# A two-layer MoE after attention on one core: an output tile moved between two products, turned blocks moved in pairs, the gate's normalisation split

## The chip, the core and the metric

One Trainium2 chip, one of its cores. The metric is device time in microseconds for one execution, the median of the runs. The engines are TensorE (PE in the profile, its weight loads PEld), VectorE (DVE), ScalarE (ACT), GpSimd (POOL) and SyncE (SP), which only issues DMAs here. Each executes its own instructions in order; they meet at semaphores.

## The reference

```python
def _attn_ref(q, k, v, n_sink, window):      # 2 x 8 heads, 768 x 64; n_sink 4, window 128
    scores = q @ k.T / sqrt(64), masked to sinks and window; softmax; @ v
def _moe_ref(x, w_in, w_out, g_ln):          # x 1536 x 512, d_ff 1024
    h = x @ w_in
    e = np.exp(h - h.max(-1)); sm = e / (e.sum(-1) + 1e-09)
    solu = h * sm
    ln = (solu - mean) / np.sqrt(var + 1e-06) * g_ln
    return ln @ w_out
def _moe2_ref(x, w_gate, w1, w2):            # 8 experts, all dense
    logits = x @ w_gate
    P = np.exp(logits - logits.max())
    for _ in range(8):
        P /= P.sum(1, keepdims=True) + 1e-09
        P /= P.sum(0, keepdims=True) + 1e-09
        P *= N / E
    for e in range(E):
        out += P[:, e:e + 1] * (np.maximum(x @ w1[e], 0.0) @ w2[e])
```

## The kernel before

Every matrix product of the two MLPs is made of three matmuls in fp32r: each operand is split into a rounded high part and the low rest, and high x high, high x low and low x high are summed (`three`, L728 to L730).

**First MLP.** 12 token tiles T. TensorE computes a tile's h in two halves of 512 columns, 12 matmuls each (`h1_half`). The SoLU of a tile goes back and forth: VectorE takes the maximum (L1250), ScalarE the exponential (L1020), VectorE the reciprocal and the product with h (L1253 to L1258) and the negated mean (L1262), ScalarE squares for the variance (L1025), GpSimd finishes the norm (L530 to L536). When three tiles are through, TensorE turns their eight blocks of 128 columns (L778); ScalarE rounds a turned block (`round_ln`, L1031) and VectorE writes its rest (`rest_ln`, L1268). Turned blocks use two PSUM banks in turn, so turn n waits for the rest of block n - 2. Tiles 4, 5, 7, 8, 10 and 11 carry four turns each, two after each half. ScalarE and VectorE do the four roundings and rests of such a tile before the SoLU of that tile. After tiles 8 and 11 follow output products (`wout`).

**Second MLP.** Expert e has four stages u = 4e .. 4e + 3, each for a quarter of d_ff; 32 stages in all, 0 to 3 written out, 4 to 27 in a loop on each engine, 28 to 31 written out. A stage computes its hidden block with a Strassen-Winograd scheme in two halves s: seven products each (`PRODUCT`, `product`), of six matmuls of 384 columns. The order is in `PRODUCTS`; a half is 1, 2, then 6, 7, 5 (`middle_sums`), then 3, 4 (`close_sums`). Products 1, 6, 5 and 3 add up in one PSUM bank, and ScalarE copies its partial sums V1, U2 and W to SBUF in between (`copy_part`, L1111): V1 after 1, U2 after 6, W after 5. Product 5 waits for the copy of U2, product 3 for that of W. VectorE forms C11, C22 and C21 (`sum_c`, L1402), ScalarE rectifies and rounds them (`relu`, L1123 to L1126), GpSimd subtracts for the low part (`rest_hidden`, L610), VectorE does so for C12 (L1408). Then come twelve output tiles E0 to E11 (`expert_out`), six matmuls of 512 columns each, which VectorE adds to `acc` (L1422, L1424, L1426). E0 stands between product 5 and product 3 of the second half and waits for the low part of C21's first block; products 1 and 2 of the next stage stand before E10. In stages 0 to 3 the outputs use two PSUM banks in turn, later three; the bank thus spared serves the gate.

**The gate** is computed in stages 0 to 3, its steps placed by two tables, `GATE_PE` and `GATE_DVE`: (stage, T) names what an engine does after output tile T. The logits are 40 matmuls of 384 columns (L914). Each of the eight Sinkhorn iterations is a small matmul that sums over tokens (L940), then, on VectorE, `divide_cols` (L1346 to L1352) and `divide_rows` of the next iteration (L1338 to L1341), one after the other. All their operands but the matmul's result are in SBUF. In the same stages GpSimd splits the next stage's weights (`split_w1`, L582 and L588).

Of the kernel before, what the change touches and what calls it, by code (L numbers as in the profile page):

```python
# [60 lines left out]
def solu_moe(nc: bass.Bass, n_sink, window, qT, kT, v, w_in, w_out, g_ln, w_gate, w_exp, out):  # L61
# [5 lines left out]
    with ExitStack() as ctx:  # L67
        def sb(name, shape, dt=F32, scope=ctx):
            return scope.enter_context(nc.sbuf_tensor(name, shape, dt))
# [32 lines left out]
        parts = sb("parts", [P, NT, 2 * EXPERTS])  # L102
        gate = sb("gate", [P, NT, EXPERTS])
        gate_now = sb("gate_now", [P, NT])
        rows = sb("rows", [P, 2, NT])
        cols = sb("cols", [P, 2, EXPERTS])
        top = sb("top", [P, 4])
        stat = sb("stat", [P, 8, NT])
        sb("to_line", [P, 24])
        NMAX, ESUM, DEN, INV, MSUM, NMU, VSUM, RSTD = range(8)  # L110


# [203 lines left out]
        def o_index(b, c):  # L316
            return DC * b + c
# [12 lines left out]
        def nth(table, u, key):  # L330

            return len(table) * u + (table.index(key) + 1)
# [9 lines left out]
        def b_bank(s):  # L342
            return bank(2 + s)[:, 0:BLK]
# [7 lines left out]
        def y_bank(u, T):  # L351
# [2 lines left out]

        GATE_PE = {(0, 1): "logits", (0, 4): "turn", (0, 7): "row", (0, 10): "spread",
                   (1, 1): 0, (1, 5): 1, (1, 9): 2, (2, 1): 3, (2, 5): 4, (2, 9): 5, (3, 1): 6, (3, 5): 7}
        GATE_DVE = {(0, 2): "logT", (0, 5): "gate", (0, 8): "negate", (0, 11): "top", (1, "g"): "rows",
                    (1, 2): 0, (1, 6): 1, (1, 10): 2, (2, 2): 3, (2, 6): 4, (2, 10): 5, (3, 2): 6, (3, 6): 7}  # L360

        block = ctx.enter_context(nc.Block())

# [281 lines left out]
        def _(pe):  # L645
# [210 lines left out]
                    pe.wait_ge(c_summed, nth(SUMS, u - 1, (C11, 1)))  # L856
                product(u, uu, 2, s, c_bank(), True)

            def middle_sums(u, uu, s):

                if first(u):
                    pe.wait_ge(t_lo, 8 * s + 8)
                pe.wait_ge(part_copied, nth(PARTS, u, (V1, s)))
                if not first(u):
                    pe.wait_ge(c_summed, nth(SUMS, u - 1, (C21, s)))
                product(u, uu, 6, s, a_bank(s), False)
                product(u, uu, 7, s, b_bank(s), True)
                pe.wait_ge(part_copied, nth(PARTS, u, (U2, s)))
                product(u, uu, 5, s, a_bank(s), False)

# [29 lines left out]

            def gate_logits():
                pe.wait_ge(wg_ready, 2)
                ops = []
                for b in range(NB):
                    s = b // 2
                    for c in range(2):
                        if b % 2 == 0:
                            ops += [(b, s, c, B11, c), (b, s, 2 + c, B21, c)]
                        else:
                            ops += [(b, s, c, B11, c), (b, s, c, T1, c), (b, s, 2 + c, B22, c)]  # L910
                for n, (b, s, c, m, k) in enumerate(ops):
                    w = wg[:, c, WG_AT - 32 * b:WG_AT - 32 * b + P]
                    for part in range(2):
                        last = pe.matmul(bank(GATE_BANK)[:, 0:BLK], w, xc(s, m, part, k),  # L914
                                         start=(n, part) == (0, 0), stop=(n, part) == (len(ops) - 1, 1))
                last.then_inc(logits_full, 1)
# [27 lines left out]
            def unit(u, uu, last=False):  # L944
                gated = isinstance(u, int) and u < 4
                middle_sums(u, uu, 0)
                open_sums(u, uu, 1)
                close_sums(u, uu, 0)
                middle_sums(u, uu, 1)
                expert_out(u, 0)  # L950
                close_sums(u, uu, 1)
                for T in range(1, NT):
                    if T == NT - 2 and not last:
                        open_sums(u + 1, uu + 1, 0)
                    expert_out(u, T)
                    if gated:
                        gate_step((uu, T))
# [12 lines left out]
        def _(act):  # L970
# [86 lines left out]
            def turned(b, f, n):  # L1057
                for k in range(f, f + n):
                    round_ln(b, k)

            def tile(T):
                exp_h(T)
                square(T)

            back(PAIRS, 0)
            exp_h(0)
# [3 lines left out]
            round_x(PAIRS - 1)  # L1070
            tile(2)
            tile(3)
            for T, b, f in ((4, 0, 0), (5, 0, 4), (6, 0, 8), (7, 1, 0), (8, 1, 4)):
                if f < FC:
                    turned(b, f, 4)
                tile(T)
            for c in range(DC):
                round_b(0, c)
            tile(9)
            for T, f in ((10, 0), (11, 4)):  # L1080
                turned(2, f, 4)
                tile(T)
            for c in range(DC):
                round_b(1, c)
# [91 lines left out]
        def _(dve):  # L1176
# [68 lines left out]

            def solu(T):
                dve.wait_ge(h1_full, T + 1)
                dve.tensor_reduce(stat[:, NMAX, T:T + 1], bank(2 * (T % 2), 2), AX.X, ALU.max,  # L1250
                                  negate=True).then_inc(nmax_ready, 1)
                dve.wait_ge(e_done, T + 1)
                dve.tensor_scalar(stat[:, DEN, T:T + 1], stat[:, ESUM, T:T + 1], EPS, None,  # L1253
                                  ALU.add).then_inc(ln_link, 1)
                dve.wait_ge(ln_link, 2 * T + 1)
                dve.reciprocal(stat[:, INV, T:T + 1], stat[:, DEN, T:T + 1]).then_inc(ln_link, 1)
                dve.wait_ge(ln_link, 2 * T + 2)
                dve.scalar_tensor_tensor(out=ln_tile(T), in0=bank(2 * (T % 2), 2),  # L1258
                                         scalar=stat[:, INV, T:T + 1], in1=ln_tile(T), op0=ALU.mult,
                                         op1=ALU.mult, accum_out=stat[:, MSUM, T:T + 1]).then_inc(solu_done, 1)  # L1260
                dve.wait_ge(solu_done, T + 1)
                dve.tensor_scalar(stat[:, NMU, T:T + 1], stat[:, MSUM, T:T + 1], -1.0 / FF, None,  # L1262
                                  ALU.mult).then_inc(nmu_ready, 1)

            def rest_ln(b, f):
                n = FC * b + f
# [37 lines left out]
            rest_x(PAIRS - 1)  # L1304
            solu(2)
            solu(3)
            for T, b, f in ((4, 0, 0), (5, 0, 4), (6, 0, 8), (7, 1, 0), (8, 1, 4)):
                if f < FC:
                    turned(b, f, 4)
                solu(T)  # L1310
            for c in range(DC):
                rest_b(0, c)
            solu(9)
            for T, f in ((10, 0), (11, 4)):
                turned(2, f, 4)
                solu(T)
            for c in range(DC):
                rest_b(1, c)
# [15 lines left out]
            def by_tile(a, n=NT):  # L1334
                return a.unsqueeze(2).to_broadcast([P, n, EXPERTS])

            def divide_rows():
                link(dve.tensor_reduce(rows[:, 0, :], gate[:, :, :], AX.X, ALU.add))  # L1338
                link(dve.tensor_scalar(rows[:, 0, :], rows[:, 0, :], EPS, None, ALU.add))
                link(dve.reciprocal(rows[:, 1, :], rows[:, 0, :]))  # L1340
                dve.tensor_tensor(gate[:, :, :], gate[:, :, :], by_tile(rows[:, 1, :]),  # L1341
                                  ALU.mult).then_inc(rows_done, 1)

            def divide_cols(it):
                dve.wait_ge(cols_full, it + 1)
                link(dve.tensor_reduce(cols[:, 0, :],  # L1346
                                       bank(GATE_BANK)[:, 0:NT * EXPERTS].rearrange("p (t e) -> p e t", e=EXPERTS),
                                       AX.X, ALU.add))

                link(dve.tensor_scalar(cols[:, 0, :], cols[:, 0, :], EPS, EXPERTS / TOK, ALU.add, ALU.mult))  # L1350
                link(dve.reciprocal(cols[:, 1, :], cols[:, 0, :]))
                link(dve.tensor_tensor(gate[:, :, :], gate[:, :, :],  # L1352
                                       cols[:, 1, :].unsqueeze(1).to_broadcast([P, NT, EXPERTS]), ALU.mult))

            def gate_step(at):
                step = GATE_DVE.get(at)
# [11 lines left out]
                elif step == "negate":  # L1368
                    dve.wait_ge(top_row, 1)
                    dve.tensor_reduce(top[0:1, 1:2], bank(GATE_BANK)[0:1, 0:P], AX.X, ALU.max,  # L1370
                                      negate=True).then_inc(top_neg, 1)
                elif step == "top":
                    dve.wait_ge(top_all, 1)
                    dve.tensor_copy(top[:, 2:3], bank(GATE_BANK)[:, 0:1]).then_inc(top_ready, 1)
                elif step == "rows":
                    dve.wait_ge(gate_exp, 1)
                    divide_rows()
                elif step is not None:
                    divide_cols(step)
                    if step < SINKHORN - 1:  # L1380
                        divide_rows()
                    else:
                        dve.sem_inc(gate_ready, 1)

            def sum_c(u, m, s):
# [107 lines left out]
```

## Time and profile before

| | |
|---|---|
| median of 3 runs | 1325.92 us (1325.79 to 1326.11) |
| profiled execution | 1328.56 us, its span 1326.8 us |
| mean granted TensorE clock | 0.993 |
| TensorE busy, matmuls / weight loads | 1263.4 / 1101.4 us, 6462 each |
| VectorE, ScalarE, GpSimd busy | 612.0, 436.1, 710.9 us |
| DMA | 53.17 MB, mean 40 GB/s |

A busy time is the union of an engine's instructions. Matmuls overlap: one of 384 columns is recorded with about 0.33 us though the next starts some 0.17 us later, so starts are read, not lengths. The idle time in brackets is that before the instruction; the engine named behind it is the releaser. 1.00 of the granted clock is 2.4 GHz, 0.50 is 1.2 GHz.

### The profile page before, as it was taken

The numbers are of one execution on the slowest core, as the hardware profiler recorded it, in microseconds if no ns is written. First come the engines' busy times: TensorE is split into PE (matmuls) and PEld (weight loads), VectorE is DVE, ScalarE is ACT, GpSimd is POOL, SyncE is SP. The second block draws the span as 40 slices with busy tenths as digits, with TensorE's granted clock in tenths as the row PEclk, the third lists the DMA queues.
The fourth block names the chain that finished last, engine by engine and source line by source line (L and its number), as shares of the span: only waits on it lengthen the run. The fifth ranks groups of instructions, "written<-read, shape, count | busy, mean of one in ns | idle before, by whom it ended". The sixth has DMA issues, their size and how long they took to land. (4 is left out here: it accounts for less than half of the span.)

```text
span 1326.8 us, 18930 instructions
## 1 busy us (share of the span) xinstructions
PE 1263.4 (95%) x6462; PEld 1101.4 (83%) x6462; DVE 612.0 (46%) x1171; ACT 436.1 (33%) x999; POOL 710.9 (54%) x768
## 2 busy tenths in 40 slices
PE   6888999999889999999999999999999999999998
PEld 3556787988777888888888888888888888888887
DVE  4886544333655444444444444444444444444444
ACT  4664443341123423222333232232222222222232
POOL 4553221574445555666555556665566666555552
PEclk9999999999999999999999999999999999999999
DMA  6661000011011111100111001110010111111102
GB/s 153 155 146 45 1 0 1 1 48 32 17 32 33 32 33 33 32 32 32 32 40 38 32 32 32 32 32 32 32 32 32 32 32 32 34 40 37 33 16 95
DMA packets 62607, 53.17 MB, mean 40 GB/s; under 512 B 9824, under 2 KB 49760, under 8 KB 62560
## 3 DMA queue, kind: packets, MB, share of 16 engines
q1 hardware_dynamic: 62560, 52.57, 13.7%
q8 instruction: 27, 0.44, 0.1%
q14 instruction: 20, 0.16, 0.0%
HBM read 49.40 MB, written 3.15 MB: 40 GB/s over the span
## 5 line engine op out<-in xcount | busy, mean ns | idle before, releaser
L610 POOL TENSOR_TENSOR ring<-sums,ring 128x384 fp32r<-128x384 f32 x192 | 194.4, 1013 | 426.0 <-ACT sums L1126 425.6
L1426 DVE SCALAR_TENSOR_TENSOR acc<-ps,gate_now,acc 128x512 f32<-128x512 f32 x336 | 252.3, 751 | 203.0 <-PE ps L730 203.0
L728 PE MATMUL ps<-ring 128*128 128x512 f32 x768 | 302.2, 393 | 10.8 <-DVE acc L1424 9.9
L730 PE MATMUL ps<-ring 128*128 128x512 f32 x768 | 302.1, 393 | 0.0
L729 PE MATMUL ps<-ring 128*128 128x512 f32 x768 | 302.1, 393 | 0.0
L1111 ACT ACTIVATE sums<-ps 128x384 f32<-128x384 f32 x192 | 93.7, 488 | 546.5 <-PE ps L730 546.4
L1402 DVE TENSOR_TENSOR sums<-ps,sums 128x384 f32<-128x384 f32 x192 | 106.7, 556 | 275.7 <-ACT sums L1111 171.4
L728 PEld LDWEIGHTS ps<-ring 128*128 128x128 f32 x768 | 145.3, 189 | 40.8 <-DVE acc L1424 9.8
L730 PEld LDWEIGHTS ps<-ring 128*128 128x128 f32 x768 | 145.1, 189 | 30.7
L729 PEld LDWEIGHTS ps<-ring 128*128 128x128 f32 x768 | 145.2, 189 | 27.4
L728 PE MATMUL ps<-xw,ring 128*128 128x384 f32 x448 | 152.0, 339 | 8.8 <-ACT sums L1111 8.7
L728 PE MATMUL ps<-xw,w_b 128*128 128x384 f32 x448 | 151.8, 339 | 6.7 <-ACT sums L1111 6.7
L1125 ACT ACTIVATE ring<-sums 128x384 fp32r<-128x384 f32 x192 | 100.7, 525 | 152.3 <-DVE sums L1402 152.3
L730 PE MATMUL ps<-xw,ring 128*128 128x384 f32 x448 | 150.2, 335 | 0.0
L730 PE MATMUL ps<-xw,w_b 128*128 128x384 f32 x448 | 150.1, 335 | 0.0
L729 PE MATMUL ps<-xw,ring 128*128 128x384 f32 x448 | 150.1, 335 | 0.0
L729 PE MATMUL ps<-xw,w_b 128*128 128x384 f32 x448 | 150.0, 335 | 0.0
L1126 ACT ACTIVATE sums<-sums 128x384 f32<-128x384 f32 x192 | 97.9, 510 | 0.0
L728 PEld LDWEIGHTS ps<-xw,ring 128*128 128x128 f32 x448 | 84.1, 188 | 16.4 <-ACT sums L1111 14.2
L728 PEld LDWEIGHTS ps<-xw,w_b 128*128 128x128 f32 x448 | 84.1, 188 | 13.7 <-ACT sums L1111 11.8
L729 PEld LDWEIGHTS ps<-xw,w_b 128*128 128x128 f32 x448 | 84.1, 188 | 2.0
L729 PEld LDWEIGHTS ps<-xw,ring 128*128 128x128 f32 x448 | 84.1, 188 | 1.9
(140 smaller groups left out, 1744.7 us busy)
## 6 DMA issues: line engine op xcount, KB each, us to landing
w_in<-w_exp SPq DMA_DIRECT2D x64, 256.0 KB, 3.2
w_raw<-w_exp SPq DMA_DIRECT2D x64, 128.0 KB, 2.8
w_raw<-w_exp SPq DMA_DIRECT2D x32, 256.0 KB, 3.2
q_sb<-qT SPq DMA_DIRECT2D x16, 192.0 KB, 4.0
k_sb<-kT SPq DMA_DIRECT2D x16, 192.0 KB, 4.1
v_sb<-v SPq DMA_DIRECT2D x16, 192.0 KB
out<-acc SPq DMA_DIRECT2D x12, 256.0 KB, 2.0
k_sb<-kT SPq DMA_DIRECT2D x16, 128.0 KB, 3.8
```

The source lines that it names most:

```text
L610: pool.tensor_tensor(h_at(1, i, b * BLK, BLK), c_sum(m), h_at(0, i, b * BLK, BLK).bitcast(F32), ALU.subtract).then_inc(h_lo_pool, 1)
L728: pe.matmul(o, ws[0], xs[0], start=first, stop=False, skip_group_check=True)
L729: pe.matmul(o, ws[0], xs[1], start=False, stop=False, skip_group_check=True)
L730: return pe.matmul(o, ws[1], xs[0], start=False, stop=last, skip_group_check=True)
L1111: act.activation(part_sum(m, s), a_bank(s), ACT.Copy).then_inc(part_copied, 1)
L1125: act.activation(h_at(0, i, b * BLK, BLK), c_sum(m), ACT.Relu)
L1126: act.activation(c_sum(m), c_sum(m), ACT.Relu).then_inc(h_hi_out, 1)
L1402: dve.tensor_tensor(c_sum(m), at, part_sum(part, s), ALU.add).then_inc(c_summed, 1)
L1426: dve.scalar_tensor_tensor(out=acc[:, T, :], in0=y_bank(u, T), scalar=gate_now[:, T:T + 1], in1=acc[:, T, :], op0=ALU.mult, op1=ALU.add).t ...
```

## The change

1. `middle_sums` of a stage's second half issues E0 after product 7 and before product 5, no longer after product 5. In stage 0 the gate's logits are issued there too, before E0, behind a wait for the last output block of the first MLP.
2. The gate's other steps of stage 0 move one tile forward on both engines. In stages 1 to 3 `divide_cols` comes after one output tile and `divide_rows` after the next; their row and column sums and reciprocals lie in the gate's PSUM bank in place of SBUF tensors.
3. In the first MLP ScalarE rounds the first pair of tile T + 1 after the exponential of tile T and the second pair after its square; VectorE writes the rests of the second pair of tile T after its maximum of T and those of the first pair of tile T + 1 after the negated mean of T.

```diff
-        rows = sb("rows", [P, 2, NT])
-        cols = sb("cols", [P, 2, EXPERTS])
...
-        GATE_PE = {(0, 1): "logits", (0, 4): "turn", (0, 7): "row", (0, 10): "spread",
+        GATE_PE = {(0, 0): "logits", (0, 3): "turn", (0, 6): "row", (0, 9): "spread",
                    (1, 1): 0, (1, 5): 1, (1, 9): 2, (2, 1): 3, (2, 5): 4, (2, 9): 5, (3, 1): 6, (3, 5): 7}
-        GATE_DVE = {(0, 2): "logT", (0, 5): "gate", (0, 8): "negate", (0, 11): "top", (1, "g"): "rows",
-                    (1, 2): 0, (1, 6): 1, (1, 10): 2, (2, 2): 3, (2, 6): 4, (2, 10): 5, (3, 2): 6, (3, 6): 7}
+        GATE_DVE = {(0, 1): "logT", (0, 4): "gate", (0, 7): "negate", (0, 10): "top", (1, "g"): "rows",
+                    (1, 2): (0, "c"), (1, 3): (0, "r"), (1, 6): (1, "c"), (1, 7): (1, "r"),
...
+                    (3, 2): (6, "c"), (3, 3): (6, "r"), (3, 6): (7, "c")}
...
-            def middle_sums(u, uu, s):
+            def middle_sums(u, uu, s, between=None):
...
                 product(u, uu, 7, s, b_bank(s), True)
+                if between is not None:
+                    if isinstance(u, int) and u < 4:
+                        gate_step((uu, 0))
+                    expert_out(u, between)
                 pe.wait_ge(part_copied, nth(PARTS, u, (U2, s)))
                 product(u, uu, 5, s, a_bank(s), False)
...
             def gate_logits():
                 pe.wait_ge(wg_ready, 2)
+                pe.wait_ge(o_out, o_index(NB, 0))
...
-                middle_sums(u, uu, 1)
-                expert_out(u, 0)
+                middle_sums(u, uu, 1, 0)
                 close_sums(u, uu, 1)
...
+            TURNED = {4: (0, 0), 5: (0, 4), 7: (1, 0), 8: (1, 4), 10: (2, 0), 11: (2, 4)}
+            def turned_pair(T, pair):
+                if T in TURNED:
+                    b, f = TURNED[T]
+                    turned(b, f + 2 * pair, 2)
             def tile(T):                       # ScalarE
                 exp_h(T)
+                turned_pair(T + 1, 0)
                 square(T)
+                turned_pair(T + 1, 1)
...
             def solu(T):                       # VectorE
                 dve.tensor_reduce(stat[:, NMAX, T:T + 1], ...)
+                turned_pair(T, 1)
                 dve.wait_ge(e_done, T + 1)
...
                 dve.tensor_scalar(stat[:, NMU, T:T + 1], ...)
+                turned_pair(T + 1, 0)
...
+            row_sum, row_inv = [bank(GATE_BANK)[:, a:a + NT] for a in (2 * P, 2 * P + 16)]
+            col_sum, col_inv = [bank(GATE_BANK)[:, a:a + EXPERTS] for a in (2 * P + 32, 2 * P + 48)]
             def divide_rows():
-                link(dve.tensor_reduce(rows[:, 0, :], gate[:, :, :], AX.X, ALU.add))
+                link(dve.tensor_reduce(row_sum, gate[:, :, :], AX.X, ALU.add))
...
+                elif step is not None and step[1] == "r":
+                    divide_rows()
                 elif step is not None:
-                    divide_cols(step)
-                    if step < SINKHORN - 1:
-                        divide_rows()
-                    else:
+                    divide_cols(step[0])
+                    if step[0] == SINKHORN - 1:
                         dve.sem_inc(gate_ready, 1)
```

## Rows read from the trace of the kernel before

**Rows 1.** Span and mean granted TensorE clock of the core.

```profile
core 0: 1326.8 us, clock 0.993
```

**Rows 2.** Waits, whole run: waiter <- releaser: us in total, times, longest.

```profile
PEld ps L728 <- ACT sums L1111: 26.0, 33, 1.6
...
PE ps L728 <- DVE acc L1424: 9.9, 5, 2.9
```

**Rows 3.** Timeline, TensorE, one loop stage: start us, length us, engine, line, operation.

```profile
730.78 0.33 PE L728 MATMUL ps<-xw,w_b 128*128 128x384 f32 x1
...
731.94 0.44 PE L728 MATMUL ps<-xw,w_b 128*128 128x384 f32 x1 [0.47 <-ACT sums L1111]
...
733.09 0.39 PE L728 MATMUL ps<-ring 128*128 128x512 f32 x1
...
734.48 0.33 PE L728 MATMUL ps<-xw,w_b 128*128 128x384 f32 x1
```

**Rows 4.** Timeline, the same stretch, ScalarE and GpSimd.

```profile
731.42 0.47 ACT L1111 ACTIVATE sums<-ps 128x384 f32<-128x384 f32 x1
...
733.29 0.49 ACT L1111 ACTIVATE sums<-ps 128x384 f32<-128x384 f32 x1 [1.40 <-PE ps L730]
...
731.59 1.00 POOL L610 TENSOR_TENSOR ring<-sums,ring 128x384 fp32r<-128x384 f32 x1 [1.38 <-ACT sums L1126]
```

**Rows 5.** Timeline, stage 0, TensorE and GpSimd.

```profile
288.94 0.33 PE L728 MATMUL ps<-xw,ring 128*128 128x384 f32 x1
...
290.88 0.44 PE L728 MATMUL ps<-xw,ring 128*128 128x384 f32 x1 [1.26 <-ACT sums L1111]
...
293.05 0.47 PE L728 MATMUL ps<-ring 128*128 128x512 f32 x1 [0.85 <-POOL ring L610]
...
298.00 2.27 PE L914 MATMUL ps<-xw,wg 128*128 128x384 f32 x12
...
305.02 0.39 PE L728 MATMUL ps<-ring 128*128 128x512 f32 x1
...
289.97 2.93 POOL L610 TENSOR_TENSOR ring<-sums,ring 128x384 fp32r<-128x384 f32 x3
```

**Rows 6.** Timeline, TensorE, a gate stage: idle before, in brackets, with its releaser.

```profile
353.23 0.47 PE L728 MATMUL ps<-ring 128*128 128x512 f32 x1 [0.67 <-DVE acc L1424]
```

**Rows 7.** Timeline, VectorE, the same gate stage.

```profile
342.45 0.69 DVE L1339 TENSOR_SCALAR rows<-rows 128x12 f32<-128x12 f32 x1
...
350.45 0.25 DVE L1346 TENSOR_REDUCE cols<-ps 128x8 f32<-128x96 f32 x1
...
351.76 0.17 DVE L1339 TENSOR_SCALAR rows<-rows 128x12 f32<-128x12 f32 x1
...
352.40 1.28 DVE L1424 TENSOR_TENSOR acc<-ps,acc 128x512 f32<-128x512 f32 x2
```

**Rows 8.** Stretches: length, busy of PE PEld DVE ACT POOL, PEclk, DMA.

```profile
178.60:182.03 3.43, 1.43 (x7) 0.89 (x6) 1.62 (x5) 2.18 (x4) 1.05 (x3) 1.00 0.00 0
182.03:185.44 3.41, 3.41 (x14) 3.30 (x14) 2.39 (x4) 1.16 (x2) 0.90 (x1) 0.50 0.00 0
287.84:294.67 6.83, 4.72 (x24) 3.85 (x23) 1.58 (x3) 3.33 (x8) 6.83 (x8) 1.00 0.24 77
```

**Rows 9.** First MLP: TensorE's turns grouped (120 to 330 us), then timeline.

```profile
L778 PE MATMUL ps<-ident,acc 128*128 128x128 f32 x96 | 15.8, 291 | 7.8 <-DVE ring L1268 7.1 <-POOL acc L536 0.7
...
159.24 1.07 PE L778 MATMUL ps<-ident,acc 128*128 128x128 f32 x6 [1.84 <-DVE ring L1268]
...
152.44 1.21 DVE L1250 TENSOR_REDUCE stat<-ps 128x1 f32<-128x1024 f32 x1
...
161.50 1.21 DVE L1250 TENSOR_REDUCE stat<-ps 128x1 f32<-128x1024 f32 x1
...
156.82 1.15 ACT L1025 ACTIVATE squares<-acc,stat 128x1024 bf16<-128x1024 f32 x1 [1.93 <-DVE stat L1262]
...
157.97 1.03 ACT L1031 ACTIVATE ring<-ps,g_col 128x384 fp32r<-128x384 f32 x2
```

More of the change, by code:

```diff
@@ L104, in solu_moe @@
         gate_now = sb("gate_now", [P, NT])
-        rows = sb("rows", [P, 2, NT])
-        cols = sb("cols", [P, 2, EXPERTS])
         top = sb("top", [P, 4])
         stat = sb("stat", [P, 8, NT])
-        sb("to_line", [P, 24])
+        sb("to_line", [P, 32])
         NMAX, ESUM, DEN, INV, MSUM, NMU, VSUM, RSTD = range(8)
@@ L1072, in _ @@
             tile(3)
-            for T, b, f in ((4, 0, 0), (5, 0, 4), (6, 0, 8), (7, 1, 0), (8, 1, 4)):
-                if f < FC:
-                    turned(b, f, 4)
+            for T in range(4, 9):
                 tile(T)
@@ L1078, in _ @@
                 round_b(0, c)
-            tile(9)
-            for T, f in ((10, 0), (11, 4)):
-                turned(2, f, 4)
+            for T in range(9, NT):
                 tile(T)
@@ L1244, in _, with turned_pair @@
             copy_pT(PAIRS - 1, 1, 1)
+            TURNED = {4: (0, 0), 5: (0, 4), 7: (1, 0), 8: (1, 4), 10: (2, 0), 11: (2, 4)}
+            def turned_pair(T, pair):
+                if T in TURNED:
+                    b, f = TURNED[T]
+                    turned(b, f + 2 * pair, 2)
             def solu(T):
@@ L1306, in _ @@
             solu(3)
-            for T, b, f in ((4, 0, 0), (5, 0, 4), (6, 0, 8), (7, 1, 0), (8, 1, 4)):
-                if f < FC:
-                    turned(b, f, 4)
+            for T in range(4, 9):
                 solu(T)
@@ L1312, in _ @@
                 rest_b(0, c)
-            solu(9)
-            for T, f in ((10, 0), (11, 4)):
-                turned(2, f, 4)
+            for T in range(9, NT):
                 solu(T)
@@ L1335, in by_tile @@
                 return a.unsqueeze(2).to_broadcast([P, n, EXPERTS])
+            row_sum, row_inv = [bank(GATE_BANK)[:, a:a + NT] for a in (2 * P, 2 * P + 16)]
+            col_sum, col_inv = [bank(GATE_BANK)[:, a:a + EXPERTS] for a in (2 * P + 32, 2 * P + 48)]
             def divide_rows():
-                link(dve.tensor_reduce(rows[:, 0, :], gate[:, :, :], AX.X, ALU.add))
-                link(dve.tensor_scalar(rows[:, 0, :], rows[:, 0, :], EPS, None, ALU.add))
-                link(dve.reciprocal(rows[:, 1, :], rows[:, 0, :]))
-                dve.tensor_tensor(gate[:, :, :], gate[:, :, :], by_tile(rows[:, 1, :]),
+                link(dve.tensor_reduce(row_sum, gate[:, :, :], AX.X, ALU.add))
+                link(dve.tensor_scalar(row_sum, row_sum, EPS, None, ALU.add))
+                link(dve.reciprocal(row_inv, row_sum))
+                dve.tensor_tensor(gate[:, :, :], gate[:, :, :], by_tile(row_inv),
                                   ALU.mult).then_inc(rows_done, 1)
@@ L1345, in divide_cols @@
                 dve.wait_ge(cols_full, it + 1)
-                link(dve.tensor_reduce(cols[:, 0, :],
+                link(dve.tensor_reduce(col_sum,
                                        bank(GATE_BANK)[:, 0:NT * EXPERTS].rearrange("p (t e) -> p e t", e=EXPERTS),
                                        AX.X, ALU.add))
-                link(dve.tensor_scalar(cols[:, 0, :], cols[:, 0, :], EPS, EXPERTS / TOK, ALU.add, ALU.mult))
-                link(dve.reciprocal(cols[:, 1, :], cols[:, 0, :]))
+                link(dve.tensor_scalar(col_sum, col_sum, EPS, EXPERTS / TOK, ALU.add, ALU.mult))
+                link(dve.reciprocal(col_inv, col_sum))
                 link(dve.tensor_tensor(gate[:, :, :], gate[:, :, :],
-                                       cols[:, 1, :].unsqueeze(1).to_broadcast([P, NT, EXPERTS]), ALU.mult))
+                                       col_inv.unsqueeze(1).to_broadcast([P, NT, EXPERTS]), ALU.mult))
             def gate_step(at):
```

2 rows, old and new, of the table GATE_DVE are left out of this document.

## The prediction, made before the changed kernel ran

> **What bounds the kernel now.** The first view is the page's first section: TensorE is busy for 1263.4 of 1326.8 us, no other engine for more than 711, and the chain that ended last is TensorE all the way. So only TensorE's own time counts: its instructions, its gaps, and the stretches at half clock. The next view is the mean granted clock, 0.993 [rows 1]. The missing 0.007 of 1326.8 us is about 9 us, which at half clock is 18 us of stretch; a single fall lasts 3.41 us [rows 8], so there are five. Each costs half of 3.41, 1.7 us. The third view, the list of waits, says where TensorE stands: once in each stage of the second MLP for a copy by ScalarE (33 waits), five times for VectorE's adds, 9.9 us in all [rows 2], and six times in the first MLP for the turned blocks, 7.8 us [rows 9]. The timeline then gives the lateness of each. The change touches all of these, so it has to be summed place by place.
>
> **Part 1: the first output tile (E0) between products 7 and 5.** One stage inside the loop, second half [rows 3]. A product is six matmuls of 384 columns. Forty such matmuls in the gate take 298.00 to 305.02, 7.02 us, so one is 0.1755 us and a product 1.05 us [rows 5]. The last three of product 7 begin at 730.78, so TensorE is through with it at 731.31. Product 5 begins at 731.94: lateness 0.63 us, shown as 0.47 of idle, because ScalarE's copy of U2 starts only at 731.42 and TensorE goes on 0.52 after that start [rows 4]. Product 5 takes 733.09 - 731.94 = 1.15, 0.10 more than an unwaited one. E0 takes 734.48 - 733.09 = 1.39. ScalarE's copy of W starts at 733.29, 0.20 after product 5 is issued, and lies wholly under E0; product 3, which needs it, starts at 734.48 unwaited.
>
> After the change the order is 7, E0, 5, 3.
> - E0 needs the low half of C21's first block, the fourth subtraction of GpSimd (L610). That one starts at 731.59 and takes 1.00 [rows 4]. From the three of stage 0, which end at 289.97 + 2.93 = 292.90, to E0 at 293.05 are 0.15 us [rows 5]. So E0 can start at 731.59 + 1.00 + 0.15 = 732.74, 1.43 us after product 7 is through. Before, E0 came at 733.09 and had the operand just 0.35 us early.
> - E0 after a wait: 1.39 + 0.10 = 1.49. The copy of U2 is done under it, so product 5 follows at once, 1.05.
> - Product 3 needs the copy of W, and nothing is left above that copy: 0.20 until it starts, 0.52 until TensorE goes on, 0.72 of lateness and 0.10 for the restart.
>
> Sum: 731.31 + 1.43 + 1.49 + 1.05 + 0.72 + 0.10 = 736.10 against 734.48, that is 1.62 us later; I take 1.6. One wait of 0.63 has been turned into two, 1.43 and 0.72. The producers don't move: the C21 chain (VectorE's sum, ScalarE's two rectifications, GpSimd) hangs on products 3 and 4 of the first half, which come before the changed place, and its order on the engines is as before. What stands behind E0's wait on TensorE is the rest of the stage, so the lateness goes into the end in full; what follows (E1 to E11, 15 us) has its operands in time in the trace and shifts with it. There are 31 such stages: 31 x 1.6 = **+49.6**. Bounds for a stage: below, E0's wait is no dearer than the one removed (0.63), price 0.8; above, the weight load sees 0.79 of idle for each such wait (26.0 in 33, [rows 2]) where the matmul sees 0.47, and if the second new wait shows that 0.32 as well, 1.9. 1.6 is nearest to the rows, as each producer is timed in this very stage.
>
> **Part 2: stage 0.** Here the forty gate matmuls now lie between product 7 and E0, and they cover both producers. Before: product 7 is through at 288.94 + 0.53 = 289.47, E0 starts at 293.05 and takes 1.49, so product 3 starts at 294.54: 5.07, and 7.02 for the gate later, 12.1. After: 7.02 + 1.39 + 1.05 + 0.72 + 0.10 = 10.3. **-1.8.** The added wait, for the last x half (VectorE), is for work done some 10 us before. What follows of the gate, each step moved one tile forward on both engines, keeps its distances: nothing.
>
> **Part 3: Sinkhorn in two parts.** With two output banks, tile T + 2 waits for the add of tile T. Count from the issue end of tile T: its add runs from 0.20 to 0.84 (two adds are 1.28). A step takes 350.45 to 352.40, 1.95 us [rows 7]; unsplit, add T + 1 starts at 2.79 and TensorE goes on 0.83 after (353.23 - 352.40, [rows 6, 7]) at 3.62 where 2.78 was due. That is the idle of 0.67. Of the five waits, three are of 2.85 (9.9 less the two short ones, over three; the longest is 2.9): there VectorE's small instructions are stretched, a tensor_scalar over 12 numbers taking 0.69 instead of 0.17 [rows 7], while GpSimd splits weights. Split: columns to 1.82, add T + 1 to 2.46, rows to 3.43, add T + 2 releases the bank at 4.26 where 4.17 is due. 0.09 for each of eight steps, 0.7 us at most. Removed: 9.9 + 5 x 0.26 (0.16 that the idle does not show, 0.10 of restart) = 11.2, and the three clock falls behind the long waits, 5.1. **-15.6.**
>
> This rests on the row and column sums in PSUM no longer being stretched, which no row of before shows for such tiny operands. Bounds: nothing stretched, -16.3; or the two multiplications still lose, like the row above, 0.52 each. Then the columns end at 2.34, add T + 1 lets go at 3.17 (0.4 late), rows end at 4.47 and add T + 2 lets go at 5.30, 0.7 late: 1.1 in each of three places, **-12**. The Trainium skill (SBUF — State Buffer, "Who interferes with whom") says that VectorE contends with GpSimd only in a two-port mode or with two SBUF inputs, and that the loser waits for the whole instruction. By that rule the gate tile beside a PSUM operand waits for nobody, the sum is the -15.6; the 0.69 against 0.17 agrees with it, as both operands were in SBUF.
>
> **Part 4: the first MLP.** Between two SoLUs with turned blocks lie 161.50 - 152.44 = 9.06 us on VectorE [rows 9]: the SoLU to the end of its square at 157.97, 5.53, then four roundings and rests, 3.53, and nothing of one under the other. TensorE waits 1.84 for that at 159.24. In the new order ScalarE rounds a pair in the 1.93 us in which it waits for VectorE before the square (two take 1.03), VectorE does the rests under the square (1.15), and the other pair goes under the next maximum (1.21) and exponential. The chain falls to about 5.5 + 0.5, below TensorE's two halves and four turns (24 matmuls at 1.39/6 = 5.6 and 1.2 or more), so TensorE becomes the bound here. Removed: 7.8 in six waits, 0.16 each that idle doesn't show, 0.25 each for the slower restart of a turned pair, 10.3; two clock falls, 3.4. I leave 0.3 for the last wait, **-13.4**. Bounds: 0 if pairs block one another, -13.7.
>
> **Sum.** +49.6 - 1.8 - 15.6 - 13.4 = **+18.8**. The profiled execution took 1328.56 us (span 1326.8 and 1.8 around it), 2.6 above the median of the runs, 1325.92; I carry the difference over: 1344.7 us.
>
> **The rivals.**
> - The clock falls in every stage or in many. For: the fall at 182.03 came after 1.43 of 3.43 us busy [rows 8]. Against: stage 0 has two waits, 1.26 and 0.85, in 287.84 to 294.67, 4.72 of 6.83 us busy, at a clock of 1.00 throughout [rows 8], and the new pair (1.27 and 0.56 of shown idle) is smaller together. A fall in half of the stages adds 15 x 1.7: 1370. The Trainium skill (TensorE: Matmul & The Clock Gate, "A second HAM failure mode: psum-queue depth-cycling") tells of short pauses between groups of matmuls that alone make the clock swing; rows 8 show two pauses a stage without it.
> - Not slower. C21's low half is there when E0 is due, because GpSimd's end in the profile is rough and its operand is really free near 731.9. Then the stage's price is 0.8, the sum 24.8 - 30.8 = -6, 1320. It decides from 1.0 us a stage down (30.8/31). For: only the end of GpSimd's instruction is uncertain. Against: it can't start before ScalarE's second rectification is out, and 0.5 us of its 1.00 would have to be unreal.
> - The first MLP gains nothing: the pairs are waited for inside the SoLU and lengthen the chain that they were to leave. 1344.7 + 13.4 = 1358. Against: each pair (1.03) is shorter than the pause it is put in (1.93).
>
> **Numbers.** Forecast 0.68; clock 0.10 (1370); not slower 0.07 (1320); no gain in the first MLP 0.10 (1358); 0.05 for a mixture that ends within 0.2% or near. A measurement of this kernel tells 0.2% (2.7 us) from no change. The likeliest one's own range, from 1.5 to 1.8 us a stage and -12 for the gate: 1341 to 1354. The range for all: 1334 to 1358. Slower 0.91, same 0.02, faster 0.07.
>
> **What would show it.** In a loop stage TensorE has two waits, one at E0's first matmul released by GpSimd's L610, about 1.3 of shown idle, one at product 3 released by ScalarE's L1111, about 0.55; the stage is 1.6 us longer. In the first MLP and the gate stages the six and the five waits are gone or below 0.3, and the clock's mean is near 1.00. A wait for GpSimd below 0.8, or a new column of half clock between 440 and 1300, would make the prediction wrong.

## The result and the profile after

The changed kernel takes **1350.63 us** (median of 4 runs, 1350.31 to 1352.34) against 1326.01 for the kernel before, run beside it: ratio 1.0184, 95% interval 1.0167 to 1.0202. That is +24.6 us; the forecast was +18.8 (1344.7, range 1334 to 1358). The profiled execution took 1350.35 us, span 1348.5, mean clock 0.997.

The list of TensorE's waits in the changed kernel (compare [rows 2]; line 729 is the first matmul of a group of three, 611 GpSimd's subtraction, 1121 ScalarE's copy):

```profile
PE ps L729 <- POOL ring L611: 32.6, 24, 1.4
PE ps L729 <- ACT sums L1121: 19.1, 33, 0.7
...
PE ps L729 <- issue: 6.7, 7, 1.0
PE ps L729 <- DVE acc L1440: 0.2, 1, 0.2
```

The 9.9 us for VectorE's adds are down to 0.2, and the waits for turned blocks are absent. New are 24 waits of 1.36 us, one in each loop stage, and 7 of 0.96 in the written-out ones (the same place, put down to nobody). The waits for ScalarE's copy are 33 again, but nearly all are for another copy: W, not U2. The timeline of a loop stage shows both (compare [rows 3] and [rows 4]):

```profile
720.54 0.33 PE L729 MATMUL ps<-xw,w_b 128*128 128x384 f32 x1
...
722.58 0.49 PE L729 MATMUL ps<-ring 128*128 128x512 f32 x1 [1.35 <-POOL ring L611]
...
724.07 0.34 PE L729 MATMUL ps<-xw,w_b 128*128 128x384 f32 x1
...
725.86 0.44 PE L729 MATMUL ps<-xw,w_b 128*128 128x384 f32 x1 [0.58 <-ACT sums L1121]
...
721.18 0.47 ACT L1121 ACTIVATE sums<-ps 128x384 f32<-128x384 f32 x1
...
725.32 0.49 ACT L1121 ACTIVATE sums<-ps 128x384 f32<-128x384 f32 x1 [3.67 <-PE ps L731]
...
721.35 0.99 POOL L611 TENSOR_TENSOR ring<-sums,ring 128x384 fp32r<-128x384 f32 x1 [1.38 <-ACT sums L1136]
```

Read it from the top: 720.54 is the last third of product 7, 722.58 is E0, 724.07 product 5, 725.86 product 3. The copy of U2 at 721.18 is now under E0's wait and costs nothing; the copy of W at 725.32 has nothing above it. From E0 of one loop stage to that of the next (722.58 to 756.10) are 33.52 us; before, the same kind of distance was 31.8.

In three stretches of the changed kernel (length, busy time of the engines, granted clock) the first MLP has no gap on TensorE, and the clock never falls in the second (compare [rows 8, 9]; the clock is the last but two of the numbers):

```profile
140.00:190.00 50.00, 50.00 (x266) 44.30 (x265) 29.57 (x59) 25.04 (x45) 13.56 (x21) 1.00 0.00 1
190.00:232.00 42.00, 42.00 (x231) 38.83 (x230) 19.70 (x39) 17.64 (x33) 12.16 (x15) 1.00 0.00 1
440.00:1320.00 880.00, 830.86 (x4107) 739.25 (x4106) 348.23 (x531) 240.19 (x528) 492.42 (x499) 1.00 0.10 31
```

The only fall ahead of the last microsecond is one of 6.83 us at 16.8 us, in the attention part, where the profile of the kernel before had none; it explains the mean clock of 0.997. It lies ahead of every changed place, and just behind it, at 25.1 us, the changed kernel is 0.75 us ahead.

In the gate's first step VectorE's small instructions keep their length while GpSimd splits weights (the split runs from 326.06 to 332.37), where [rows 7] had one at 0.69. The last row, from stage 0, is the one addition or multiplication of the gate with both inputs still in SBUF. It was stretched, to 1.07 us; in the kernel before, where no split ran beside it, it took 0.26:

```profile
327.30 0.17 DVE L1368 TENSOR_SCALAR ps<-ps 128x8 f32<-128x8 f32 x1
...
329.43 0.25 DVE L1359 TENSOR_TENSOR gate<-gate,ps 128x96 f32<-128x96 f32 x1
...
326.06 1.85 POOL L583 TENSOR_SCALAR ring<-w_raw 128x896 fp32r<-128x896 f32 x2
...
327.87 4.50 POOL L589 TENSOR_TENSOR ring<-w_raw,ring 128x448 fp32r<-128x448 f32 x4
...
295.67 1.07 DVE L1383 TENSOR_TENSOR gate<-parts 128x96 f32<-128x96 f32 x1
```

Where the time went, by points that both timelines have. The columns are the start in the kernel before, the start in the changed one, and the difference that has piled up until then:

| point on TensorE | before | after | piled up |
|---|---|---|---|
| first turned block | 145.88 | 145.14 | -0.7 |
| after the second group of turns and the product behind it | 229.10 | 215.14 | -14.0 |
| product 3 of stage 0 (before: 294.51, the logits of 7.02 still to come) | 301.5 | 286.46 | -15.1 |
| product 3 of stage 4 | 448.09 | 423.97 | -24.1 |
| product 3 of stage 27, end of the loop | 1179.98 | 1195.49 | +15.5 |
| product 3 of stage 31 | 1306.30 | 1328.00 | +21.7 |

### The profile page after: what moved, and what is told of

Same layout as the page of the kernel before. It is cut to its first block, busy times and chain, and to the rows that moved or that the text cites. A ratio compares the mean times of both kernels' runs of the same rounds, so it can differ in the third digit from the quotient of the medians.

```text
span 1348.5 us, 18938 instructions
## 1 busy us (share of the span) xinstructions
PE 1260.0 (93%) x6462; PEld 1096.1 (81%) x6462; DVE 596.4 (44%) x1171; ACT 431.4 (32%) x999; POOL 710.5 (53%) x768
## 4 chain that ended last, share of the span: by engine, by line
PE 71%; POOL 13%; issue 9%; ACT 2%; DVE 2%; SPq 1%; POOLq 0%; DMA 0%; DVEq 0%
PE ps L729 23%; PE ps L731 22%; PE ps L730 22%; POOL ring L611 6%; POOL ring L603 5%; POOL ring L599 2%; ACT sums L1121 1%; ACT probs L979 1%; PE ps L658 1%; PE ps L676 1%; PE ps L779 1%; DVE probs L1210 1%; PE ps L701 1%; POOL probs L492 1%; PE ps L920 1%
## 5 line engine op out<-in xcount | busy, mean ns | idle before, releaser
L729 PEld LDWEIGHTS ps<-xw,ring 128*128 128x128 f32 x448 | 84.1, 188 | 17.3 <-ACT sums L1121 14.2
L729 PEld LDWEIGHTS ps<-xw,w_b 128*128 128x128 f32 x448 | 84.1, 188 | 16.3 <-ACT sums L1121 14.4
```

The lines of the kernel that those rows point to most:

```text
L729: pe.matmul(o, ws[0], xs[0], start=first, stop=False, skip_group_check=True)
```

## The experiments

Each ran in 4 executions beside 7 of the kernel before, whose median was 1327.95 us with the first batch (tile put back, move alone and both swaps) and 1326.58 with the second (the other four). The changed kernel's own 1350.63 was measured beside 1326.01. So a comparison across these batches is uncertain by the 1 to 2 us that their bases differ.

| kernel | us | ratio to before (95%) | difference |
|---|---|---|---|
| tile put back | 1297.61 | 0.9775 (0.9759, 0.9791) | -30.3 |
| move alone | 1380.86 | 1.0394 (1.0377, 1.0411) | +52.9 |
| swap, tile put back | 1283.19 | 0.9666 (0.9650, 0.9682) | -44.8 |
| swap, tile moved | 1336.03 | 1.0060 (1.0044, 1.0077) | +8.1 |
| sums in SBUF, tile put back | 1301.67 | 0.9800 (0.9778, 0.9823) | -24.9 |
| tile after product 3 | 1350.50 | 1.0176 (1.0148, 1.0204) | +23.9 |
| pairs alone | 1316.44 | 0.9916 (0.9891, 0.9941) | -10.1 |
| swap, ring put back | 1282.19 | 0.9657 (0.9634, 0.9681) | -44.4 |

**The tile put back.**

```diff
                 if between is not None:
                     if isinstance(u, int) and u < 4:
                         gate_step((uu, 0))
-                    expert_out(u, between)
                 pe.wait_ge(part_copied, nth(PARTS, u, (U2, s)))
                 product(u, uu, 5, s, a_bank(s), False)
+                if between is not None:
+                    expert_out(u, between)
```

> The changed kernel with the first output tile put back behind product 5; the gate's logits stay between products 7 and 5 of stage 0, and the pairs and the split Sinkhorn steps stay. Theory (the move alone costs, 1.72 us in a loop stage, 1.56 in a written-out one, the other parts save 13.2 and 15.7 us, stage 0 now 2.6): 1326.0 - 31.5 = 1294.5 us, and the loop stage is 31.8 us again. Rival A (the longer stages come from where the ring now lies in SBUF, not from the order): the loop stage stays near 33.5 us and the time near 1348. Rival B (part of the early gains is owed to the moved tile): time above 1300.

Measured 1297.61, 53.0 below the changed kernel (54.9 if each is taken against its own base); the loop stage is 31.82 us again (mean of 22 distances). It is 3.1 above the expectation, which started from a base 1.9 lower than this batch's. The ring lies where it lay in the changed kernel, so its place is not what made the stages longer. All of the second MLP's loss is the moved tile's, and the early gains don't hang on it.

**The move alone** on the kernel before: the same move, E0 between products 7 and 5, and no other line changed.

> The kernel before with nothing but the first output tile between products 7 and 5 in all 32 stages. Theory: 24 x 1.72 + 7 x 1.56 + 1.9 in stage 0, where nothing covers the two waits, = +54.1, 1380.1 us; TensorE's clock falls as often as before (five times). Rival A (placement in SBUF makes the longer stage): 1326. Rival B (the two pauses also let the clock fall in the gate stages, whose long waits come on top): 1385 or more.

Measured +52.9. In stage 0, where no logits cover the two waits, they stand bare:

```profile
293.57 0.47 PE L728 MATMUL ps<-ring 128*128 128x512 f32 x1 [3.37 <-POOL ring L610]
...
296.92 0.41 PE L728 MATMUL ps<-xw,ring 128*128 128x384 f32 x1 [0.67 <-ACT sums L1112]
```

So the move costs 53 us by itself, and the other parts give back 28 to 30 of these. The four executions took 1379.1 and 1379.9 us at a mean clock of 0.996, 1381.8 at 0.991 and 1385.7 at 0.988: the two pauses do not fix the number of falls, it differs from one execution to the next. The profile is that of the slowest. Between 140 and 440 us it has 27.3 us at half clock where the one before had 17.1, two stretches of it 6.83 long and in the gate stages, as rival B had it; its time of 1385 or more was met by this one execution of four.

**Swap on VectorE, tile put back.**

```diff
-                rest_hidden(u, 0)
                 sum_c(u, C21, 0)
+                rest_hidden(u, 0)
```

> The kernel of the first experiment with one more edit: VectorE forms C21 of the first half before it writes the low part of C12, not after it. Theory (in the kernel before product 5 of the second half waits because ScalarE comes to the copy of U2 only after C21's two rectifications, and C21 was late by VectorE's 0.57 us behind C12): the copy starts 0.57 us earlier, the 0.73 us a loop stage and 0.5 us a written-out stage go nearly whole: 1294.5 - 19 = 1275.5 us, loop stage 31.1 us. Rival (C21's sum is held by product 4, or ScalarE by something else): unchanged from the first experiment, 1294.5.

Measured 14.4 below the tile put back, not 19. The direction is the theory's. The timeline of a loop stage shows C21's sum at once behind product 4, and ScalarE's copy of U2 at 725.76, 0.47 ahead of the end of product 7 where it was 0.11 behind (731.42 against 731.31, [rows 4]):

```profile
724.32 0.56 DVE L1421 TENSOR_TENSOR sums<-ps,sums 128x384 f32<-128x384 f32 x1 [1.39 <-PE ps L731]
724.80 0.55 DVE L1427 SCALAR_TENSOR_TENSOR ring<-ps,ring 128x384 fp32r<-128x384 f32 x1
...
725.76 0.47 ACT L1122 ACTIVATE sums<-ps 128x384 f32<-128x384 f32 x1
...
725.70 0.34 PE L729 MATMUL ps<-xw,ring 128*128 128x384 f32 x1
...
726.28 0.45 PE L729 MATMUL ps<-xw,ring 128*128 128x384 f32 x1
```

726.28 - 725.70 is 0.58 where 0.53 is unwaited, and the next group comes 0.64 later: 0.05 of lateness and 0.11 of restart remain. The first is what the step from the copy to TensorE gives, 725.76 + 0.52 = 726.28. The loop stage is 31.29 us, 0.53 less and not 0.73; the written-out one 31.25, 0.33 less.

**The same swap in the changed kernel** (tile moved).

> The changed kernel with the same swap on VectorE and the tile where the change put it. Theory (the moved tile waits for the chain C21 sum, two rectifications, GpSimd's subtraction): the chain comes 0.57 us earlier, so each of 31 stages is shorter by 0.57: 1350.6 - 17.7 = 1332.9 us; the wait at the moved tile shrinks from 1.35 to about 0.8 of shown idle, the one at product 3 stays 0.58. Rival (the tile waits for something else on GpSimd, such as the split of the output weights): unchanged, 1350.6.

```profile
1113.18 0.49 PE L729 MATMUL ps<-ring 128*128 128x512 f32 x1 [0.80 <-POOL ring L611]
...
1116.47 0.44 PE L729 MATMUL ps<-xw,w_b 128*128 128x384 f32 x1 [0.58 <-ACT sums L1121]
```

The first wait shrank by 0.45 to 0.59, the second stayed. The time fell by 14.6 to 1336.03 (by the spans of the two profiles 14.2; each against its own base 16.5), not by the 17.7 expected: the loop stage is 33.03 us, 0.52 less, and a written-out one only 0.3 less. E0 waits for the C21 chain, since advancing that chain alone advanced E0.

**The tile one place later**, on the kernel before: `expert_out(u, 0)` between products 3 and 4 of the second half.

> The kernel before with the first output tile of a stage one place later, between products 3 and 4 of the second half. Nothing is above ScalarE's copy of W then, and the tile itself never waits. Theory (an uncovered copy of W costs 0.72 us and 0.10 for the restart, whatever stands around it): 32 x 0.82 = +26 us, 1354 us, a second wait in each stage at product 3 of 0.55 to 0.6 of shown idle beside the old one at product 5. Rival (the wait at product 3 in the changed kernel is owed to the late tile before it): 1328.

```profile
475.44 0.45 PE L728 MATMUL ps<-xw,w_b 128*128 128x384 f32 x1 [0.48 <-ACT sums L1112]
...
477.34 0.44 PE L728 MATMUL ps<-xw,w_b 128*128 128x384 f32 x1 [0.58 <-ACT sums L1112]
```

The wait for W is 0.58 here too, with no late tile ahead of it, and the loop stage grows by 0.87 (32.69). This is W's price by itself. The total is 2 us under the +26 expected, though 32 x 0.87 would be +27.8. The two profiles bear the difference out between them: this one has two falls of the clock between 140 and 440 us where the one before had five, 27.8 - 3 x 1.7 = 22.7, and their spans differ by 21.4. For the medians it is not shown, as the mean clocks of the runs overlap (0.991 to 0.995 here, 0.989 to 0.995 before).

**Row and column sums in SBUF**, tile put back: the four PSUM slices become slices of `rows` and `cols` again. This also puts the ring back at its old address.

> The kernel of the first experiment (tile put back, pairs, split steps) with the row and column sums and their reciprocals in SBUF again. Theory (VectorE's instructions with all operands in SBUF are held up by GpSimd's split of the weights, those with one operand in PSUM are not): in the first step of stages 1, 2 and 3 the tensor_scalar takes 0.6 to 1.0 us instead of 0.17 and the multiplication 0.9 to 1.1 instead of 0.25; TensorE waits about 0.9 and 1.3 us there again, three times: 1297.6 + 7.5 = 1305 us. Rival (moving and splitting the steps was what freed them, the place of the sums does nothing): 1297.6.

```profile
323.45 1.86 POOL L585 TENSOR_SCALAR ring<-w_raw 128x896 fp32r<-128x896 f32 x2
...
325.26 4.48 POOL L591 TENSOR_TENSOR ring<-w_raw,ring 128x448 fp32r<-128x448 f32 x4
...
324.74 0.59 DVE L1371 TENSOR_SCALAR cols<-cols 128x8 f32<-128x8 f32 x1
...
325.60 0.93 DVE L1373 TENSOR_TENSOR gate<-gate,cols 128x96 f32<-128x96 f32 x1
...
327.45 0.17 DVE L1360 TENSOR_SCALAR rows<-rows 128x12 f32<-128x12 f32 x1
...
327.92 0.83 DVE L1362 TENSOR_TENSOR gate<-gate,rows 128x96 f32<-128x96 f32 x1
...
327.31 0.50 PE L731 MATMUL ps<-ring 128*128 128x512 f32 x1 [0.79 <-DVE acc L1445]
```

The stretch is back, and with it a wait of 0.79 and one of 0.23 in each of three stages. It is 4.1 us worse than with the sums in PSUM by the medians, 5.4 by each one's own base (-24.9 against -30.3), and 4.6 by the two traces over stages 0 to 3. The 7.5 expected were too many, since in the row part only the multiplication was held (0.83), not the tensor_scalar (0.17).

The rows also show how long a held instruction takes: a tensor_scalar ends 0.03 us, a multiplication 0.10 to 0.12 us behind the GpSimd instruction beside it, in all the held ones of this kernel and of the kernel before. The tensor_scalar of 324.74 ends at 325.33, GpSimd's pair at 323.45 + 1.86 = 325.31; the multiplications end at 326.53 and 328.75, and GpSimd's first and third of four at about 326.4 and 328.6 (4.48 / 4 for each). The tensor_scalar at 327.45 fell between the second and the third and went free, while in [rows 7] the same instruction, at 342.45, began inside a GpSimd instruction that ran from 341.98 to 343.11, and ended at 343.14 after 0.69.

The larger share of the gate's gain, the three falls of the clock with it, stays with the sums in SBUF, so it comes from the splitting and the steps' new places. Sums in PSUM with the steps unsplit were not tried.

**The pairs alone**, on the kernel before.

> The kernel before with the pairs of turned blocks inside the SoLU and nothing else. Theory: the six waits of the first MLP and two falls of the clock go, -13.2, 1314.8 us. Rival (the gain seen in that part belongs to the moved addresses of the tensors, or the pairs lengthen the SoLU chain and part of the gain comes back later): less than 8 us.

Measured -10.1 by the medians; by the two profiles -13.4 between the first turned block and the point behind the second group of turns, and -12.1 at the end. The waits of the first MLP are gone, but a fall of the clock came in stage 0, where the kernel before had none in its profile; it cost 1.6 us:

```profile
276.20:279.60 3.40, 1.34 (x7) 1.06 (x7) 0.27 (x1) 1.64 (x4) 3.40 (x5) 1.00 0.38 133
279.60:283.00 3.40, 3.40 (x9) 2.82 (x10) 0.81 (x2) 0.94 (x2) 3.32 (x5) 0.50 0.06 22
283.00:286.40 3.40, 3.40 (x19) 3.14 (x18) 1.37 (x4) 1.40 (x3) 0.27 (x1) 1.00 0.01 2
```

The two pauses before it are the same, 1.26 and 0.85, as in the stretch of [rows 8] that had the clock at 1.00.

**Swap, with the ring back at its old address** (`to_line` of 64 in place of 32 numbers).

> The kernel of the swap experiment with a padding of 64 instead of 32 numbers a partition ahead of the large tensors, so that the ring lies where it lay in the kernel before. Theory (matmuls that read the ring in the changed kernel are 1.4 ns longer at 384 columns and 0.7 ns shorter at 512 owing to its place): 84 x 16 matmuls lose 1.9 us less, 72 x 32 gain 1.7 us less: 1283, no change beyond 0.5 us, but the two spacings go back to 174.1 and 228.2 ns. Rival (the spacings differ from one chip or run to the next, not by place): spacings stay at 175.6 and 227.4.

Measured 1282.19. In the loop the spacing from start to start of matmuls of 384 columns that read the ring went from 175.9 to 174.1 ns (before: 174.1), and that at 512 columns from 227.5 to 228.1 ns (before: 228.2), as expected. Matmuls that read `w_b`, which did not move, stay at 174.1 to 174.5. The kernel with the sums in SBUF, whose ring lies at the old address too, has 174.1 and 228.1, so it is the address and not the run. Place sets the spacing by up to 1%, the two effects nearly cancel, and the total is unchanged within the runs. This and the swap kernel are the fastest here, 3.4% below the kernel before.

## Why the prediction was right, and by how much it was short

- **The moved tile** (part 1): the mechanism stood as written. Step by step in the loop stage above: E0's wait 722.58 - 721.07 = 1.51 (1.43 forecast), E0 1.49 (1.49), product 5 with W's lateness 725.86 - 724.07 = 1.79 (1.77). The mis-sized term is the step from GpSimd to TensorE: 722.58 - 721.35 = 1.23 after GpSimd's start where I took 1.15 from stage 0, which is written out. In the loop 23 stages cost 39.6 us (+15.5 from -24.1), 1.72 each; in the last four 6.2, 1.55 each. With the four moved tiles of the gate stages (6.4, see there) the move cost 52.2 us, and the 49.6 of the forecast were 2.6 short.
- **Stage 0**: -1.8 forecast. From 289.47 to product 3 it took 12.1 with the logits before and, from the logits' start at 276.19 to 286.46, 10.3 after: -1.8. The table has only -1.1 between its second and third point, because 0.6 had been lost before the logits: the ring's new address made the matmuls that read it slower, and the three kernels that have the pairs and the ring at its old address (sums in SBUF, pairs alone, ring put back) do not lose it. That the gate's other steps keep their distances was not quite so: the addition of 1.07 us now lies beside GpSimd's split, and TensorE waits 0.19 for VectorE at 297.68.
- **The gate**: -15.6 forecast. Between product 3 of stage 0 and of stage 4 -9.0 piled up; the four moved tiles in it cost 3 x 1.55 + 1.72 = 6.4: -15.4. With the sums in SBUF some 4.6 us of it would have stayed away, so the sentence on two SBUF inputs, of the Trainium skill (SBUF — State Buffer, "Who interferes with whom"), is borne out by 0.93 against 0.25 and by 1.07 against 0.26 in stage 0.
- **The first MLP**: -13.4 forecast, -13.3 between the first two points of the table, and -13.4 there in the profile of the pairs alone. That kernel's median gave -10.1; 1.6 of the missing 3.2 is the fall of the clock in stage 0, the rest is within what executions of one program differ by.
- **The base**: the profile that I read took 1328.56, its runs 1325.92. I carried the 2.6 us over as if they were the profiler's. They aren't: the changed kernel's profile (1350.35) lies among its runs. The spans differ by 21.7, the medians by 24.6. The executions of the kernel before ran from 1325.8 to 1331.7, those of the move alone from 1379.1 to 1385.7 with their mean clock going from 0.996 to 0.988, so there two or three us are what one or two falls make. In the kernel before the clock does not account for the spread: of the 14 executions beside the experiments the fastest, 1325.96, had a mean clock of 0.992 and the slowest, 1331.67, had 0.991. What made the profiled execution 2.6 us longer stays open.
- **The rivals.** The clock did not fall between 440 and 1320 us, so that one is out for this kernel; but the reason I gave, that stage 0 has two such pauses without a fall, was weak, as the pairs alone show a fall behind the very same two. Not slower: refuted by the 1.35 us wait. No gain in the first MLP: refuted by the stretch without a gap, and by the pairs alone.
- **The size of the miss.** The spans of the two profiles differ by 21.7, 2.9 more than the 18.8 of the forecast: 2.6 for the moved tile, 0.6 for the ring's place, 0.3 for the gate and the first MLP, less 0.7 that was gained ahead of the first changed place (2.8; the rest is rounding). Another 2.9 is the base, the medians' 24.6 against 21.7. The two make the 5.8 between forecast and result. The terms had the right causes and nearly the right sizes; the forecast did not come near by errors that cancel, both misses go the same way.

## What to carry to other kernels

An instruction group put above one producer's latency uncovers what it covered before: list what the group hides at the old place, and when its own operands arrive, ahead of counting what it hides at the new one. Here E0 had its operand 0.35 us early, so it could not go ahead of a product of 1.05 us without a wait. Where a consumer waits for the last of a chain over three engines, look for an in-order neighbour that can go behind it; exchanging two VectorE instructions gave 14.4 us, about as much as the pairs or the whole rework of the gate. A sum read off one profiled execution holds for that execution: laid on its 1328.56 us the +18.8 gives 1347.4, 3.0 from the 1350.35 of the changed kernel's profile. Price every stall with what it does to the clock in more than one execution.

## What was not expected of the hardware

- TensorE goes on 1.22 to 1.27 us after the start of GpSimd's subtraction in the 24 stages inside the loop (1.23 in most) and 1.09 after it in the seven written-out ones (1290.52 to 1291.61); for ScalarE's copy it is 0.51 to 0.54 in both, but 0.63 once, in stage 0. E0 stands behind three waits, product 3 behind one; that this makes the difference was not tried.
- The same two pauses of 1.26 and 0.85 us were followed by half clock in one program and by full clock in another; falls per execution vary for one program.
- Moving a tensor by 128 bytes a partition changed the spacing of matmuls that read it by +1.8 ns at 384 columns and -0.6 ns at 512.
- A VectorE instruction that GpSimd holds up ends 0.03 to 0.12 us behind the GpSimd instruction beside it, so the same small instruction costs 0.17 or 0.69 us by where it falls.
